# Gate logits of the first expert stage on VectorE in place of TensorE

### What does this kernel compute?

```python
def _moe_ref(x, w_gate, w1, w2):          # x (3072, 512), w_gate (512, 8)
    logits = x @ w_gate
    expert_idx = np.argmax(logits, axis=1)
    ...                                   # gate_w: softmax value of the chosen expert
    for e in range(E):
        mask = expert_idx == e
        h = np.maximum(x[mask] @ w1[e], 0.0)
        out[mask] = gate_w[mask, None] * (h @ w2[e])
    return out

def reference(...):
    x = attention(q, k, v)                # 4 sinks, window of 128
    x = _moe_ref(x, moe_w_gate, moe_w1, moe_w2)
    return _moe2_ref(x, ...)              # the same with logits = x @ w_gate + modality_bias[modality_id]
```

### Which lines change?

The logits of the second layer's gate are made on VectorE: for each of the 8 experts one operation multiplies the 512 values of each row with that expert's gate vector, present on all partitions, and sums them into one column of `parts`; the product itself goes to a PSUM tile that nothing reads. The gate vectors are stored by two broadcasts at the first stage's start, two of them in `work` and six in a buffer of their own. Turning y, its copy on ScalarE and the gate matmuls are gone, and rank stands behind both halves of y. On VectorE the choice now stands ahead of the low part of x, and the first four pieces of a split ahead of the finding of places. To make room, some constants live only through the attention.

```diff
+EARLY, NEARLY = places([("masks", 4 * KEYS), ("before", P), ("pay", TILES * PAY)])
+FIRST_CONST, FIRST_EARLY = P, 4 * KEYS
...
-        sp.dma_start(dram["gate_sb"], dram["w_gate2"]).then_inc(small_loaded, 16)
...
-    (xin, xhi, xlo, hid, hThi, hTlo, yrow, yT, paybuf, small, logits, score, onehot,
+    (xin, xhi, xlo, hid, hThi, hTlo, yrow, paybuf, small, logits, score, onehot,
      place, place1, expout, position, absent, index, leaving) = bufs["sbuf"]
-    h_ps, hT_ps, x_ps, y_ps, yT_ps, g_ps = bufs["psum"]
-    logit_ps, rank_ps, total_ps = g_ps[:, 0:8], g_ps[:, 8:16], g_ps[:, 16:24]
+    h_ps, hT_ps, x_ps, y_ps, products, g_ps = bufs["psum"]
+    rank_ps, total_ps = g_ps[:, 8:16], g_ps[:, 16:24]
+    near, rest, parts = dram["work"][:, 0:2 * D], bufs["gate_rest"][:, :], bufs["parts"]
...
+        if gating:
+            sp.dma_start(near, dram["w_gate2"][0:2 * D].partition_broadcast(P)).then_inc(gate_loaded, 16)
+            sp.dma_start(rest, dram["w_gate2"][2 * D:E * D].partition_broadcast(P)).then_inc(gate_loaded, 16)
...
-                    if half == 0 and g and gating:
-                        turn_y(t)
                 pe.wait_ge(x_loaded, t * 16 + 32)
                 pe.wait_ge(x_lo, t + 1)
                 turn_x()
-            elif g and gating:
-                turn_y(t)
...
-            if g and gating:
-                pe.wait_ge(yT_ready, t - 1)
-                if not (isinstance(t, int) and t == 2):
-                    pe.wait_ge(pos_ready, t - 2)
-                for c in range(DC):
-                    mm = pe.matmul(logit_ps, yT[:, c, :], dram["gate_sb"][:, c * E:(c + 1) * E],
-                                   start=(c == 0), stop=(c == DC - 1), skip_group_check=True)
-                mm.then_inc(logits_done, 1)
             if y:
                 if h:
                     y_half(0)
-                    if g and gating:
-                        rank(t)
                 y_half(1).then_inc(y_ready, 1)
-                if g and gating and not h:
+                if g and gating:
                     rank(t)
             elif g and gating:
                 rank(t)
@@ -1078,12 +1080,6 @@
                         mm = pe.transpose(hT_ps[:, half, c * P:(c + 1) * P], hid[:, f:f + P], ident)
                     mm.then_inc(h_turned, 1)
...
-        def turn_y(t):
-            pe.wait_ge(y_kept, t - 1)
-            for c in range(DC):
-                mm = pe.transpose(yT_ps[:, c * P:(c + 1) * P], yrow[:, c * P:(c + 1) * P], ident)
-            mm.then_inc(y_turned, 1)
...
-                    if half == 0 and g and gating:
-                        keep_yT(t)
                 act.wait_ge(x_turned, t + 2)
 
                 nc.scalar.copy(xhi[:, :, :].rearrange("p c n -> p (c n)"), x_ps[:, :]).then_inc(x_hi, 1)
-            elif g and gating:
-                keep_yT(t)
             if g and gating:
                 act.wait_ge(gmax_ready, t - 1)
                 nc.scalar.activation(expout[:, :], logits[:, :], ACT.Exp, bias=small[:, 1:2],
@@ -1134,6 +1126,8 @@
...
+                    if gating:
+                        act.wait_ge(parts_ready, t * E - E)
                 nc.scalar.activation(yrow[:, 0:D], y_ps[:, :], ACT.Copy, scale=paybuf[:, 1:2]).then_inc(y_kept, 1)
...
         def iteration(t, h, y, g):
-            if h:
-                split = entry(dve, tab, T_SPLIT + t, 1)
-                d = entry(dve, tab, T_SLOT + t, 2 * E)
-                keep_xlo(t + 1)
             if g and gating:
-                dve.wait_ge(logits_done, t - 1)
+                dve.wait_ge(y_kept, t - 1)
+                if isinstance(t, int) and t == 2:
+                    dve.wait_ge(gate_loaded, 32)
+                for e in range(E):
+                    weights = near[:, e * D:(e + 1) * D] if e < 2 else rest[:, (e - 2) * D:(e - 1) * D]
+                    if e > 0:
+                        dve.wait_ge(parts_ready, t * E - 2 * E + e)
+                    dve.sem_inc(gate_steps, 1)
+                    nc.vector.tensor_tensor_reduce(products[:, :], yrow[:, 0:D], weights, 1.0, 0.0, ALU.mult, ALU.add,
+                                                   parts[:, e:e + 1]).then_inc(parts_ready, 1)
+                dve.wait_ge(parts_ready, t * E - E)
                 dve.wait_ge(pay_kept, t - 1)
-                nc.vector.tensor_tensor(logits[:, :], logit_ps, yrow[:, D + 2:D + 2 + E], ALU.add)\
+                nc.vector.tensor_tensor(logits[:, :], parts[:, :], yrow[:, D + 2:D + 2 + E], ALU.add)\
                   .then_inc(dve_choice, 1)
                 dve.wait_ge(dve_choice, t * 4 - 7)
                 choose_expert(nc, dve, (dve_choice, t * 4 - 7), logits[:, :], small, score, chosen,
@@ -1187,6 +1182,13 @@
                 dve.wait_ge(dve_chosen, t * 2 - 2)
                 nc.vector.tensor_scalar(onehot[:, :], chosen[:, :], absent[:, 1:2], None, ALU.mult)\
                   .then_inc(onehot_ready, 1)
+            if h:
+                split = entry(dve, tab, T_SPLIT + t, 1)
+                d = entry(dve, tab, T_SLOT + t, 2 * E)
+                keep_xlo(t + 1)
+                with dve.If(split > 0):
+                    for k in range(NW1):
+                        stream.split_lo(nc.vector.tensor_tensor, dve, d + 1, (d + 1) % 2, k)
             if g and gating:
                 dve.wait_ge(rank_ready, t - 1)
                 dve.wait_ge(gsum_ready, t - 1)
@@ -1198,10 +1200,6 @@
                     dve.wait_ge(pos_ready, 1)
                     first_used(nc, dve, dram["first_own"][1], cst, carry_out, dram["firstf"][1], dram["first"][1],
                                score, place1, dram["first_known"][1])
-            if h:
-                with dve.If(split > 0):
-                    for k in range(NW1):
-                        stream.split_lo(nc.vector.tensor_tensor, dve, d + 1, (d + 1) % 2, k)
...
-        "w_gate2": moe2_w_gate.reshape(DC, P, E).transpose(1, 0, 2).reshape(P, DC * E),
+        "w_gate2": moe2_w_gate.T.reshape(E * D),
```

More of the change, by code:

```diff
@@ L55, with places @@
 NW1 = 4
[L58 to L66, removed]
+def places(widths):
+    at, found = 0, {}
+    for name, w in widths:
+        found[name] = (at, w)
+        at += w
+    return found, at
+CONST, NCONST = places([("ident", P), ("descend", E), ("bucket0", 2 * E), ("k128", E * TILES), ("upto", E * E),
+                        ("tgrid", TMAX * E), ("tline", TMAX), ("dgrid", E * E)])
+EARLY, NEARLY = places([("masks", 4 * KEYS), ("before", P), ("pay", TILES * PAY)])
+FIRST_CONST, FIRST_EARLY = P, 4 * KEYS
 T_TILES, T_EXPERTS, T_OFFSET, T_BASE, T_SLOT, T_SPLIT, T_LOAD, T_NEXT, T_EXPERT = (
@@ L86, in constants @@
 def constants():
-    c = np.zeros((P, NCONST), np.float32)
+    c, early = np.zeros((P, NCONST), np.float32), np.zeros((P, NEARLY), np.float32)
     def put(name, a):
-        at, w = CONST[name]
-        c[:, at:at + w] = np.asarray(a, np.float32).reshape(-1, w)
+        at, w = CONST[name] if name in CONST else EARLY[name]
+        (c if name in CONST else early)[:, at:at + w] = np.asarray(a, np.float32).reshape(-1, w)
     r, j = np.arange(P)[:, None], np.arange(P)[None, :]
@@ L116, in constants @@
     put("dgrid", np.repeat(np.arange(E), E)[None])
-    return c
+    return c, early
 def attention(nc, block, sb, ps, sem, cst, dram, stream, carry):
@@ L141, in attention, with of_early @@
     oT = sb("oT", [P, PAIRS, P], F32)
-    masks = cst("masks").rearrange("p (a n) -> p a n", a=4)
+    early = sb("early", [P, NEARLY], F32)
+    def of_early(name):
+        at, w = EARLY[name]
+        return early[:, at:at + w]
+    masks = of_early("masks").rearrange("p (a n) -> p a n", a=4)
     gate_wide = sb("gate_wide", [P, PAIRS, GATE_COLS], F32)
@@ L278, in _ @@
           .then_inc(dram["const_loaded"][1], 16)
+        sp.dma_start(early[:, FIRST_EARLY:], dram["consts_early"][:, FIRST_EARLY:])\
+          .then_inc(dram["const_loaded"][1], 16)
         sp.dma_start(gate_wide[:, :, :].rearrange("p k n -> p (k n)"), dram["w_gate1"]).then_inc(small_loaded, 16)
-        sp.dma_start(dram["gate_sb"], dram["w_gate2"]).then_inc(small_loaded, 16)
         sp.dma_start(modal[:, :], dram["modality"].bitcast(I32)).then_inc(small_loaded, 16)
@@ L418, in _ @@
                       skip_group_check=True)
-        pe.wait_ge(dram["const_loaded"][0], 16)
+        pe.wait_ge(dram["const_loaded"][0], 32)
         def step(s, b):
@@ L447, in _ @@
         act.dma_start(dram["consts_sb"][:, 0:FIRST_CONST], dram["consts"][:, 0:FIRST_CONST])\
+           .then_inc(dram["const_loaded"][0], 16)
+        act.dma_start(early[:, 0:FIRST_EARLY], dram["consts_early"][:, 0:FIRST_EARLY])\
            .then_inc(dram["const_loaded"][0], 16)
@@ L536, in _ @@
         nc.vector.memset(ones, 1.0).then_inc(ones_ready, 1)
-        pay = cst("pay").rearrange("p (g w) -> p g w", w=PAY)
+        pay = of_early("pay").rearrange("p (g w) -> p g w", w=PAY)
         def prepare_gate():
-            dve.wait_ge(dram["const_loaded"][1], 16)
```

(29 more changed lines are left out.)

### What did one profiled run look like?

One profiled execution on the slowest core, in us unless ns is written; L12 is line 12 of the kernel. 1 busy time (PEld: TensorE's weight loads), 2 busy tenths in 40 slices (PEclk: granted clock), 3 DMA queues, 4 the chain that ended last, 5 costly groups with the idle time before them and its releaser, 6 DMA issues.

```text
span 1031.9 us, 24044 instructions
## 1 busy us (share of the span) xinstructions
PE 983.0 (95%) x5907; PEld 784.6 (76%) x5911; DVE 485.3 (47%) x1715; ACT 483.8 (47%) x1166; POOL 237.3 (23%) x355
## 2 busy tenths in 40 slices
PE   7999999997899999999999999789999999999995
PEld 4777777774688888888888888558888888888884
DVE  4687787878456334562546632735111151111141
ACT  5778888784346234363535533415222252222251
POOL 2134343432012111311222311211111121212211
PEclk7899999998999999999999999899999999999998
DMA  5233333353663311542345511057111151111110
GB/s 183 73 116 126 104 114 124 113 185 110 234 225 114 120 42 42 185 150 86 102 139 197 184 45 32 17 203 286 44 49 41 41 177 67 41 41 41 41 43 1
DMA packets 45124, 110.36 MB, mean 107 GB/s; under 512 B 5932, under 2 KB 6812, under 8 KB 45088
## 3 DMA queue, kind: packets, MB, share of 16 engines
q1 hardware_dynamic: 36064, 86.91, 24.8%
q0 software_dynamic: 8880, 22.43, 6.0%
q10 hardware_dynamic: 144, 0.60, 0.2%
HBM read 86.32 MB, written 25.46 MB: 108 GB/s over the span
## 4 chain that ended last, share of the span: by engine, by line
PE 80%; DVE 7%; ACT 5%; issue 5%; DMA 1%; SPq 1%; DVEq 1%; ACTq 0%; POOL 0%; POOLq 0%
PE y_ps L1011 10%; PE y_ps L1013 10%; PE y_ps L1012 10%; PE h_ps L1011 10%; PE h_ps L1012 9%; PE h_ps L1013 9%; PE hT_ps L1078 4%; PE attn_out L368 3%; PE scores L317 3%; PE turned L344 2%; PE x_ps L996 2%; ACT probs L465 2%; PE g_ps L1058 2%; PE attn_misc L395 2%; DVE scores L576 2%
## 5 line engine op out<-in xcount | busy, mean ns | idle before, releaser
L1011 PE MATMUL h_ps<-slots,xhi 128*128 (+1 forms) x440 | 181.4, 412 | 5.5 <-DVE xlo L1163 5.2
L1011 PE MATMUL y_ps<-slots,hThi 128*128 x440 | 181.6, 413 | 3.9 <-DVE hTlo L1218 3.9
L1012 PE MATMUL y_ps<-slots,hThi 128*128 x440 | 174.5, 396 | 0.0
L1013 PE MATMUL y_ps<-slots,hTlo 128*128 x440 | 174.4, 396 | 0.0
L1012 PE MATMUL h_ps<-slots,xhi 128*128 (+1 forms) x440 | 174.3, 396 | 0.0
L1013 PE MATMUL h_ps<-slots,xlo 128*128 (+1 forms) x440 | 174.0, 395 | 0.0
L1111 ACT ACTIVATE hid<-h_ps 128x512 f32<-128x512 f32 x110 | 65.9, 599 | 193.6 <-PE h_ps L1013 193.6
L1218 DVE TENSOR_TENSOR hTlo<-hT_ps,hThi 128x512 fp32r<-128x512 f32 x110 | 70.9, 686 | 181.4 <-ACT hThi L1142 181.4
L1163 DVE TENSOR_TENSOR xlo<-x_ps,xhi 128x512 fp32r<-128x512 f32 x57 | 39.4, 691 | 240.6 <-ACT xhi L1117 236.6
L1137 ACT ACTIVATE yrow<-y_ps,paybuf 128x512 f32<-128x512 f32 x55 | 37.9, 688 | 218.4 <-PE y_ps L1013 218.4
L862 DVE TENSOR_TENSOR slots<-staging,slots 128x1024 f32 (+1 forms) x96 | 113.3, 1238 | 6.3 <-ACT slots L856 3.8
(11 more groups left out here) (188 smaller groups left out, 1526.7 us busy)
## 6 DMA issues: line engine op xcount, KB each, us to landing
staging<-in_w SPq DMA_DIRECT2D x48, 1024.0 KB, 5.9
xin<-bucket SPq DMA_DIRECT2D x57, 256.0 KB, 2.7
raw<-in_qk SPq DMA_DIRECT2D x24, 520.0 KB, 3.4
values<-in_v SPq DMA_DIRECT2D x24, 256.0 KB, 3.6
bucket<-zeros POOLq DMA_DIRECT2D x10, 264.0 KB, 3.2
bucket<-zeros SPq DMA_DIRECT2D x6, 264.0 KB, 2.8
paybuf<-bucket POOLq DMA_DIRECT2D x55, 8.0 KB, 2.1
consts<-in_consts ACTq DMA_DIRECT2D x1, 584.0 KB, 5.9
```

The source lines that it names most:

```text
L1011: pe.matmul(out, lhs_hi[:, c, :], hi, start=(start and k == 0), stop=False, skip_group_check=True)
L1012: pe.matmul(out, lhs_hi[:, c, :], lo, start=False, stop=False, skip_group_check=True)
L1013: mm = pe.matmul(out, lhs_lo[:, c, :], hi, start=False, stop=(stop and k == len(chunks) - 1), skip_group_check=True)
```

### How long did it take before?

| | |
|---|---|
| median of 3 runs | 1032.53 us (1031.65 to 1032.76) |
| the profiled execution: its own time, its span | 1033.39 us, 1031.9 us |
| busy: PE / PEld / DVE / ACT / POOL | 983.0 / 784.6 / 485.3 / 483.8 / 237.3 us |
| the chain that ended last | PE 80%, DVE 7%, ACT 5%, issue 5% |
| gate matmuls (L1058), the share of the chain | 2% |
| VectorE busy in 26 us of the first expert stage, 572 to 598 us | 17.44 us |
| VectorE busy in the next 26 us, 598 to 624 us | 8.40 us |

### What was expected?

The prediction took TensorE to bound the first expert stage. From 1032.5 us it booked -36 for spared TensorE work, +36 for waits at splits, +12 for lower clock and +4 for start and end: about 1048 us, range 1018 to 1068.

### Did it help?

Run time went up by 6.1%.

The changed kernel takes 1096.21 us (median of 4 runs, 1093.57 to 1097.92) against 1032.30 us for the kernel before: 1.0613 times the time, 95% interval 1.0593 to 1.0632. It is 64 us slower, outside the predicted range of 1018 to 1068 us.

What follows compares the result with a forecast made beforehand.

Steps and rivals of the forecast that it cites:

- The direction: Whole kernel: predicted slower with chance 0.71, faster 0.23, within 0.2% 0.06.
- the wait: Tiles with a split: TensorE's rank waits for VectorE's splits, operations and choice, about 6 us each, six times, +36 us.
- the length of the eight operations: VectorE, each gated tile: eight 512-column operations estimated at 5.7 us from four 1024-column passes, fixed costs and waits.
- VectorE's busy time: Plain tile: about 4.6 us before, near 10.3 us after, inside a TensorE tile of 12.6 us, so no wait.
- lower clock: TensorE after each wait in the split tiles: some ten slower matmuls cost 2 us more, +12 us in all.
- The gain: First expert stage: turning of y and gate matmuls leave TensorE's path, 1.4 us off some 26 tiles, -36 us.
- Seven splits, not six: Gated tiles of the first expert stage: six experts with split weights were counted, giving +36 us of waits.
- Start and end: Broadcast of the gate's rows at the start and eight operations in series behind the last tile: +4 us.

### Why was the prediction wrong?

**The main cause of the measured outcome is VectorE's time in the tiles around an expert's split.** Eight operations a tile cost it 7.5 us, the split of an expert's weights 9.3 us, and together with the rest of a tile that makes 22.7 us from one one-hot to the next (VectorE makes a one-hot of each tile's chosen experts, and TensorE counts the rows' ranks from it), where TensorE needs about 12.6 us (the interval in which VectorE waited for TensorE once its operations were shortened). The kernel before took 14.07 us an interval on average. Seven intervals with a split are +60 of the +64 us. What the runs show: with the logits back on TensorE and all else as changed, the kernel took 1029.3 us; with the eight operations shortened from 7.5 to 5.7 us it took 1057.1 us. So the operations are the cause, by their time, and not the order of the work around them.

**The direction and the wait were right.** The prediction said slower, with TensorE waiting at rank for a one-hot that stands behind splits and operations on VectorE, and this is the wait that grew, from 2.7 to 70.5 us.

**The step that failed is the length of the eight operations: 5.7 us estimated, 7.5 us measured.** The estimate scaled four 1024-column passes (4.63 us) and added some 1.1 us for fixed costs and a wait between each pair; measured were 2.9 us above those 4.63. It didn't count the accumulator's read (0.14 us) as an instruction of its own, and the gap between this read and the next operation alone is 0.19 us, seven times a tile. VectorE's busy time was close: 10.3 us of work were predicted for a plain tile, and it was busy 10.32 us. What was missed is time in which VectorE stands idle between its own instructions. Most of the gap is a semaphore increment that its sequencer executes ahead of each operation: without it the operations start 0.80 us apart and not 0.95, and the kernel took 1070.7 us. The tie to the read just before costs another 0.15 us: with each operation waiting for the last but one as well, and every other product in a second bank, they start 0.65 us apart, the eight take 5.7 us, and the kernel took 1057.1 us, inside the predicted range of 1018 to 1068 us. The trace of before had a sign of it: its attention stage ran operations of the same kind with no wait between them, and each brings its read of 0.14 us.

**How far this step carries.** Predicted were 16 us on top of the kernel before, measured were 64. With the eight at 5.7 us the stage (from its third low part of x to the last one-hot) took 414.9 us and not 448.3, so 33 of the missing 48 us are this step. An interval with a split then took 20.6 us, which is the predicted sum of 12.6 us for the tile, 6 for the wait and 2 for a lower clock. That the sum fits is partly luck: VectorE's own work sets this interval, and no run shows 2 us for the clock in it.

**The gain was mis-sized with it.** The sum booked -36 us: 1.4 us off each of 26 tiles, since a plain tile was to fit VectorE's work into TensorE's 12.6 us without a wait. But VectorE took 13.3 us for a plain tile, so TensorE no longer bound it, and the 19 intervals without a split gained 10 us. With TensorE's spared work put back as dead work the kernel took 1106.1 us, 10 us more than the changed kernel, and the split intervals did not move. The 3 us between 10.3 and 13.3 us are VectorE's idle time: about 1.3 us in the seven gaps between the eight operations, 1.33 us in which its sequencer reads two registers ahead of the low part of x, and small gaps. The kernel before did the same reads while VectorE was idle anyway. With the reads issued under the operations the kernel took 1082.8 us, 13 us less.

**Seven splits, not six.** That is one more interval, 8.6 us longer than the average of before.

**The lower clock was over-sized.** The prediction gave it 12 us. After a wait TensorE did run at the lower level for some microseconds (granted clock 0.64 on average in the 7 us from 443 us on, the first matmuls 0.43 us apart, then 0.23), but VectorE hardly waited for it: all that the 19 intervals without a split exceed 13.3 us is 4.6 us together.

**Start and end were under-sized:** 4 us against some 11 us. The first one-hot stands behind a split and the first 7.5 us of operations, and came 6.9 us later, counted from the stage's third low part of x; the last one stands behind eight operations with no other work and came 4.3 us later. That low part of x itself came 1.2 us later than in the kernel before, and in the run with the dead work 6 us earlier than in the changed kernel, both ahead of the first of the eight operations; why the stage's start varies stays open.

### What carries over to other kernels?

Before work is moved to an engine that looks half idle, add up that engine's time in the fullest iteration and not over the span: 47% busy on average was 13.6 of 15.2 us in the tile with a split, and the waits that made up the rest of the other tiles vanish as soon as the engine sets the pace. What they hid then costs time, such as register reads and semaphore increments. What is taken off the old bottleneck counts only until the new one is reached: here 10 of 36 us. Where an operation with an accumulator runs many times in a row, price it by the distance between starts in the form that will run, waits included.

### What did the runs show of the hardware?

- The distance between starts of one 128x512 multiply-and-sum with its accumulator read was 0.65 us where it waits for the last but one and writes another bank than the one before, 0.80 us where it waits for the one before, and 0.95 us with a semaphore increment in between. The Trainium skill, "VectorE: DVE Perf Modes", section "The DRAIN you can't avoid", says that a semaphore after each of a row of copies costs nothing extra. The operations here come with an accumulator's read, and the trace differs: tied to the read of the one before, and in one bank, they lost 0.15 us each.
- Two register reads with their checks and branches held VectorE's sequencer for 1.33 us; issued while operations ran, they vanished from VectorE's waits, and the kernel went from 1096.2 to 1082.8 us.
- With half of each split moved to GpSimd, its 128x1024 subtraction took 2.76 us apiece, and VectorE's operation with both inputs in SBUF took 2.5 us, not 0.70, while it ran. The Trainium skill, "SBUF — State Buffer", section "Who interferes with whom", says that such a VectorE instruction contends with a GpSimd instruction that reads SBUF; the trace agrees, and the factor here is 3.6.
